# Reordered parts, larger landing rows and column halves in a fused linear-attention kernel

### Which function is being tuned?

```python
# attention, for each batch and head; D = 48, S = 768
for t in range(S):
    state = alpha[:, :, t, :, None] * state + np.einsum('bhd,bhe->bhde', k[:, :, t], v[:, :, t])
    y[:, :, t] = np.einsum('bhd,bhde->bhe', q[:, :, t], state)
x = y.transpose(0, 2, 1, 3).reshape(B, S, H * D)          # 384 features
# network 1 (384 -> 1024 -> 384)
x_prev = x shifted by one token
xk = mu_k * x + (1.0 - mu_k) * x_prev
xr = mu_r * x + (1.0 - mu_r) * x_prev
k = np.maximum(xk @ w_k, 0.0)
x2 = 1.0 / (1.0 + np.exp(-(xr @ w_r))) * (k * k @ w_v)
# network 2 (384 -> 1024 -> 384): conv_out is a convolution of h over 3 tokens, feature by feature
h = np.maximum(x2 @ w_in, 0.0)
out = (h / (1.0 + np.exp(-conv_out))) @ w_out
```

### What was edited?

A pair's two heads now take columns 0 to 63 and 64 to 127 of TensorE when the masked scores multiply `vz`: the output matmuls of the two heads have a stationary operand of 64 columns each and write different partitions of `ps_y`, and the state's matmuls for all pairs come first, with a stationary operand of 128 columns. The update's moving operand grows from 96 to 128 columns. The second head's last 16 features land on partitions 96 and up, so the features of `xT` are in another order, and the rows of `w_k`, `w_r`, `mu_k` and `mu_r` are permuted on the host. ScalarE copies `ps_y` in five pieces instead of nine, and VectorE adds two pieces (step J) onto partitions 96 to 127. Queries and keys of a chunk land as one run of 4 KB on each partition and decays in their own transfer with its own semaphore. Step E is the part of D that checks the decays on ScalarE. The lists of steps are reordered, and an activation at the start of ScalarE's program reads a Sigmoid.

```diff
 PE2 = 2 * D
+QK = 2 * NP * CH
+RAW = QK + 1 + NP * GAP
 GD, GF = DM // P, FF // P
...
-FRONT = [("R", 0), ("A1", 3), ("D", 5), ("R", 1), ("R", 2), ("A2", 3), ("G", 3), ("K", 0), ("K", 1), ("A1", 4), ("K", 2),
-         ("A2", 4), ("G", 4), ("K", 3), ("K", 4), ("A1", 5), ("K", 5), ("K", 6), ("A2", 5), ("K", 7), ("Q", 7),
+FRONT = [("R", 0), ("A1", 3), ("D", 5), ("E", 5), ("R", 1), ("R", 2), ("A2", 3), ("G", 3), ("K", 0), ("J", 3), ("K", 1), ("A1", 4), ("K", 2),
+         ("K", 3), ("A2", 4), ("G", 4), ("K", 4), ("J", 4), ("A1", 5), ("K", 5), ("K", 6), ("A2", 5), ("K", 7), ("Q", 7), ("J", 5),
...
-BACK = [("D", 0), ("V", 2), ("S", 2), ("R", 3), ("D", 1), ("R", 4), ("R", 5), ("K", 8), ("K", 9), ("A1", 0), ("K", 10),
-        ("D", 2), ("A2", 0), ("G", 0), ("K", 11), ("A1", 1), ("K", 12), ("A2", 1), ("G", 1), ("K", 13), ("A1", 2), ("K", 14),
-        ("A2", 2), ("K", 15), ("Q", 15), ("X", 0), ("X", 1), ("X", 2), ("V", 3), ("D", 3), ("G", 2), ("X", 3), ("X", 4), ("X", 5),
-        ("V", 4), ("D", 4), ("V", 5), ("S", 5)]
+BACK = [("V", 2), ("D", 0), ("E", 0), ("S", 2), ("R", 3), ("D", 1), ("E", 1), ("R", 4), ("R", 5), ("K", 8), ("K", 9), ("A1", 0), ("K", 10),
+        ("D", 2), ("E", 2), ("A2", 0), ("G", 0), ("K", 11), ("J", 0), ("A1", 1), ("K", 12), ("A2", 1), ("G", 1), ("K", 13), ("J", 1), ("A1", 2), ("K", 14),
+        ("A2", 2), ("K", 15), ("Q", 15), ("J", 2), ("X", 0), ("X", 1), ("X", 2), ("V", 3), ("D", 3), ("E", 3), ("G", 2), ("X", 3), ("X", 4), ("X", 5),
+        ("V", 4), ("D", 4), ("E", 4), ("V", 5), ("S", 5)]
...
-FIRST = [("D", 0), ("D", 1), ("A1", 0), ("D", 2), ("A2", 0), ("G", 0), ("A1", 1), ("A2", 1), ("G", 1), ("A1", 2), ("D", 3), ("A2", 2), ("G", 2),
-         ("X", 0), ("X", 1), ("X", 2), ("R", 0), ("A1", 3), ("X", 3), ("R", 1), ("X", 4), ("R", 2), ("X", 5),
-         ("D", 4), ("A2", 3), ("G", 3), ("K", 0), ("K", 1), ("A1", 4), ("K", 2), ("D", 5), *FRONT[FRONT.index(("A2", 4)):]]
+FIRST = [("D", 0), ("E", 0), ("D", 1), ("E", 1), ("A1", 0), ("D", 2), ("E", 2), ("A1", 1), ("A2", 0), ("G", 0), ("J", 0), ("A1", 2),
+         ("A2", 1), ("G", 1), ("J", 1), ("D", 3), ("A2", 2), ("G", 2), ("J", 2), ("X", 0), ("X", 1), ("X", 2), ("R", 0), ("A1", 3), ("X", 3),
+         ("R", 1), ("X", 4), ("R", 2), ("X", 5), ("E", 3), ("D", 4), ("A2", 3), ("G", 3), ("K", 0), ("E", 4), ("J", 3), ("K", 1),
+         ("A1", 4), ("K", 2), ("D", 5), ("E", 5), *FRONT[FRONT.index(("K", 3)):]]
...
-WARMING = {("D", 0): 25, ("A1", 0): 8, ("A1", 1): 4, ("A1", 2): 4, ("A2", 2): 26}
+WARMING = {("D", 0): 25, ("A1", 0): 4, ("A2", 2): 24}
...
-PIECES = [(0, 0, 96, 0, 0), (1, 0, 32, 0, 96), (1, 32, 32, 1, 0), (1, 64, 32, 1, 32),
-          (2, 0, 64, 1, 64), (2, 64, 32, 2, 0), (3, 0, 32, 2, 32), (3, 32, 32, 2, 64), (3, 64, 32, 2, 96)]
+MAIN = 32
+REST = D - MAIN
+WIDE = 2 * 64
+
+
+PIECES = [(0, 64, 0, 3, 0, 0), (64, 32, 0, 3, 64, 0), (0, 32, 3, 1, 96, 0), (64, 32, 3, 1, 96, 1), (32, 32, 3, 1, 96, 2)]
+
+
+JOINED = [(0, 3, 32, 0), (3, 1, 96, 2)]
+
+
+FEATURES = []
+for pair in range(3):
+    a, b = 2 * D * pair, 2 * D * pair + D
+    FEATURES.append([(0, a, D), (D, b + MAIN, REST), (64, b, MAIN)])
+FEATURES[0] += [(96, 6 * D, MAIN)]
+FEATURES[1] += [(96, 7 * D, MAIN)]
+FEATURES[2] += [(96, 6 * D + MAIN, REST), (96 + REST, 7 * D + MAIN, REST)]
+PARTS = sum(len(runs) for runs in FEATURES)
...
-                raw = [sb(f"raw{i}", [ROWS, 3, NP, GAP]) for i in range(3)]
-                vz = [sb(f"vz{i}", [P, NP, 3, D]) for i in range(3)]
+                raw = [sb(f"raw{i}", [ROWS, RAW]) for i in range(3)]
+                vz = [sb(f"vz{i}", [P, NP, WIDE]) for i in range(3)]
...
                 probs = [sb(f"probs{i}", [P, 2 * NP, CH]) for i in range(2)]
-                state = [sb(f"state{i}", [ROWS, NP, PE2]) for i in range(2)]
-                grown = sb("grown", [ROWS, NP, PE2])
+                state = [sb(f"state{i}", [ROWS, NP, WIDE]) for i in range(2)]
+                grown = sb("grown", [ROWS, NP, WIDE])
                 ones = sb("ones", [P, CH])
...
             consts = sem("consts")
-            raw_in = [attention(f"raw_in{i}") for i in range(3)]
+            alpha_in = [attention(f"alpha_in{i}") for i in range(3)]
+            qk_in = [attention(f"qk_in{i}") for i in range(3)]
             v_in = [attention(f"v_in{i}") for i in range(3)]
...
                             sp.wait_ge(raw0_zeros, 1)
-                        sp.dma_start(raw[i][64 * a:64 * a + D, :, :, 0:CH], qka[b, c, a]).then_inc(raw_in[i], 16)
+                        rows = slice(64 * a, 64 * a + D)
+                        sp.dma_start(alpha_rows(raw[i])[rows], qka[b, c, a, :, 2]).then_inc(alpha_in[i], 16)
+                        sp.dma_start(raw[i][rows, 0:QK], qka[b, c, a, :, 0:2].rearrange("r k p t -> r (k p t)"))\
+                          .then_inc(qk_in[i], 16)
                     hold(sp, y_done, b, NC, c - 2)
-                    sp.dma_start(vz[i][:, :, :, :], v[b, c]).then_inc(v_in[i], 16)
+                    sp.dma_start(vz[i][:, :, :], v[b, c]).then_inc(v_in[i], 16)
...
                     hold(pool, decay_done, b, NC, c + 1)
-                    nc.gpsimd.tensor_tensor(qds[:, :, 1:GAP], raw[c % 3][:, 0, :, 0:CH], qds[:, :, 1:GAP],
+                    nc.gpsimd.tensor_tensor(qds[:, :, 1:GAP], head_rows(raw[c % 3], 0), qds[:, :, 1:GAP],
                                             ALU.mult).then_inc(qd_done, 1)
...
                         hold(act, mix_done, b, NX, NX)
-                    for m, (p, r0, rows, g, q0) in enumerate(PIECES):
-                        last = nc.scalar.activation(xT[q0:q0 + rows, g, 1 + c * CH:1 + (c + 1) * CH],
-                                                    ps_y[r0:r0 + rows, p * CH:(p + 1) * CH], ACT.Copy)
-                    last.then_inc(xT_done, 1)
+                    cols = slice(1 + c * CH, 1 + (c + 1) * CH)
+                    for r0, rows, p, n, q0, g in PIECES:
+                        last = nc.scalar.activation(xT[q0:q0 + rows, g:g + n, cols],
+                                                    ps_y[r0:r0 + rows, p * CH:(p + n) * CH]
+                                                    .rearrange("r (p t) -> r p t", p=n), ACT.Copy)
+                    last.then_inc(xT_copied, 1)
...
                 if attends:
+                    nc.scalar.activation(unread[:, :], xT[:, 0, 0:1], ACT.Sigmoid)
                     act.wait_ge(bounds_done, 1)
...
                     i, total = c % 2, after[c % 2]
-                    flat = raw[c % 3][:, :, :, :].rearrange("r k p t -> r (k p t)")
-                    n = NP * GAP
-                    alphas, before = flat[:, n:2 * n], flat[:, n - 1:2 * n - 1]
-                    hold(dve, raw_in[c % 3], b, 64, 32 * (c // 3 + 1))
+                    alphas, before = raw[c % 3][:, QK + 1:RAW], raw[c % 3][:, QK:RAW - 1]
+                    hold(dve, alpha_in[c % 3], b, 64, 32 * (c // 3 + 1))
                     hold(dve, state_done, b, NC - 1, max(c - 2, 0))
...
                     hold(dve, scores_done, b, NC, c - 1)
-                    nc.vector.tensor_tensor(kd[i][:, :, :], total[:, :, 1:GAP], raw[c % 3][:, 2, :, 0:CH],
+                    hold(dve, qk_in[c % 3], b, 64, 32 * (c // 3 + 1))
+                    nc.vector.tensor_tensor(kd[i][:, :, :], total[:, :, 1:GAP], head_rows(raw[c % 3], 1),
                                             ALU.mult).then_inc(kd_done, 1)
...
                     for a in range(2):
-                        rows, cols = slice(64 * a, 64 * a + D), slice(a * D, (a + 1) * D)
-                        upd = ps_update[rows, 0:NP * PE2].rearrange("r (p e) -> r p e", p=NP)[:, :, cols]
+                        rows, cols = slice(64 * a, 64 * a + D), slice(64 * a, 64 * a + (64 if a else D))
+                        upd = ps_update[rows, 0:NP * WIDE].rearrange("r (p e) -> r p e", p=NP)[:, :, cols]
                         if c == 0:
...
                     for a in range(2):
-                        rows, cols = slice(64 * a, 64 * a + D), slice(a * D, (a + 1) * D)
+                        rows, cols = slice(64 * a, 64 * a + D), slice(64 * a, 64 * a + (64 if a else D))
                         last = nc.vector.tensor_tensor(state[(c + 1) % 2][rows, :, cols], grown[rows, :, cols],
-                                                       after[(c + 1) % 2][rows, :, 0:1].to_broadcast([D, NP, D]),
+                                                       after[(c + 1) % 2][rows, :, 0:1].to_broadcast([D, NP, 64 if a else D]),
                                                        ALU.mult)
                     last.then_inc(state_done, 1)
+
+                def join(b, c):
+                    hold(dve, xT_copied, b, NC, c + 1)
+                    cols = slice(1 + c * CH, 1 + (c + 1) * CH)
+                    for p, n, q0, g in JOINED:
+                        x = xT[q0:q0 + 32, g:g + n, cols]
+                        last = nc.vector.tensor_tensor(x, ps_y[96:P, p * CH:(p + n) * CH]
```

(65 more changed lines are left out.)

### Where does the old version spend its time?

One profiled execution on the slowest core, in us unless ns is written; L12 is line 12 of the kernel. 1 busy time (PEld: TensorE's weight loads), 2 busy tenths in 40 slices (PEclk: granted clock), 3 DMA queues, 4 the chain that ended last, 5 costly groups with the idle time before them and its releaser, 6 DMA issues.

```text
span 609.5 us, 10973 instructions
## 1 busy us (share of the span) xinstructions
PE 579.3 (95%) x3824; PEld 563.9 (93%) x3824; DVE 432.9 (71%) x663; ACT 361.4 (59%) x791; POOL 40.1 (7%) x52
## 2 busy tenths in 40 slices
PE   6998999998999998999998999999999999999993
PEld 6897899897999897999897999999999999999993
DVE  6879978678668678668678664867677767767662
ACT  3587675466575566575566565646566556655551
POOL 3106001001001001001001000000000000000000
PEclk9998999999999999999999999999999999999997
DMA  9993513505613504513501015600101202002002
GB/s 142 271 193 62 86 34 78 105 21 111 86 33 73 107 19 108 86 32 70 110 19 39 0 20 201 201 21 3 75 21 59 78 1 79 1 0 80 1 0 81
DMA packets 44439, 42.79 MB, mean 70 GB/s; under 512 B 2800, under 2 KB 39024, under 8 KB 44400
## 3 DMA queue, kind: packets, MB, share of 16 engines
q1 hardware_dynamic: 40944, 37.58, 28.1%
q10 hardware_dynamic: 3456, 4.72, 2.3%
HBM read 32.85 MB, written 9.44 MB: 69 GB/s over the span
## 4 chain that ended last, share of the span: by engine, by line
PE 41%; DVE 27%; ACT 17%; issue 8%; DVEq 0%; ACTq 0%
PE ps_mm L100 10%; PE ps_mm L102 9%; PE ps_mm L101 9%; DVE cv L817 5%; DVE gate L825 5%; DVE cv L820 5%; ACT cv L575 5%; ACT gate L581 4%; PE ps_y L956 3%; PE ps_y L957 2%; ACT h L567 2%; PE ps_y L958 2%; PE ps_scores L929 2%; DVE qd L726 2%; DVE after L716 2%
## 5 line engine op out<-in xcount | busy, mean ns | idle before, releaser
L778 DVE TENSOR_TENSOR sq<-relu 128x384 f32<-128x384 f32 x64 | 35.5, 556 | 80.1 <-ACT relu L633 79.3
L491 ACT ACTIVATE xT<-ps_y 32x128 f32<-32x128 f32 (+2 forms) x216 | 58.3, 270 | 47.7 <-PE ps_y L958 45.0
L100 PE MATMUL ps_mm<-xm_k,wk 128*128 128x384 f32 x192 | 68.5, 357 | 2.3 <-DVE xm_k L772 2.3
L102 PE MATMUL ps_mm<-xm_k,wk 128*128 128x384 f32 x192 | 65.2, 339 | 0.0
L101 PE MATMUL ps_mm<-xm_k,wk 128*128 128x384 f32 x192 | 65.0, 339 | 0.0
L100 PE MATMUL ps_mm<-sqs,wv 128*128 128x384 f32 x192 | 64.6, 336 | 0.0
L102 PE MATMUL ps_mm<-sqs,wv 128*128 128x384 f32 x192 | 64.5, 336 | 0.0
L101 PE MATMUL ps_mm<-sqs,wv 128*128 128x384 f32 x192 | 64.5, 336 | 0.0
L581 ACT ACTIVATE gate<-cv 128x768 f32<-128x768 f32 x32 | 27.1, 847 | 60.0 <-DVE cv L820 56.4
L830 DVE TENSOR_TENSOR gs<-gate,gs 128x768 fp32r<-128x768 f32 x32 | 30.7, 958 | 29.2 <-ACT gs L586 29.2
L633 ACT ACTIVATE relu<-ps_mm 128x384 f32<-128x384 f32 x64 | 31.4, 490 | 29.0 <-PE ps_mm L102 28.2
(11 more groups left out here) (135 smaller groups left out, 1597.5 us busy)
## 6 DMA issues: line engine op xcount, KB each, us to landing
raw<-in_qka SPq DMA_DIRECT2D x48, 288.0 KB, 5.8
vz<-in_v SPq DMA_DIRECT2D x24, 288.0 KB, 2.9
x_scratch<-rs ACTq DMA_DIRECT2D x24, 192.0 KB, 1.9
x<-x_scratch SPq DMA_DIRECT2D x12, 384.0 KB, 4.4
out_y<-ys SPq DMA_DIRECT2D x24, 192.0 KB, 2.1
sq_landing<-in_w_k SPq DMA_DIRECT2D x3, 512.0 KB, 8.1
stage<-in_w_in SPq DMA_DIRECT2D x3, 512.0 KB, 5.7
stage<-in_w_out SPq DMA_DIRECT2D x8, 192.0 KB, 3.8
```

The lines of the kernel that those rows point to most:

```text
L100: nc.tensor.matmul(out_ap, w_hi, x_hi, start=first, stop=False)
L102: return nc.tensor.matmul(out_ap, w_lo, x_hi, start=False, stop=last)
L491: last = nc.scalar.activation(xT[q0:q0 + rows, g, 1 + c * CH:1 + (c + 1) * CH], ps_y[r0:r0 + rows, p * CH:(p + 1) * CH], ACT.Copy)
L778: nc.vector.tensor_tensor(sq[n % 2][:, :], relu[n % 4][:, :], relu[n % 4][:, :], ALU.mult).then_inc(sq_done, 1)
```

### How long did it take before?

| What | Value |
|---|---|
| median of 3 runs (lowest to highest) | 610.42 us (609.4 to 611.26) |
| the profiled execution, its span | 611.26 us, 609.5 us |
| busy PE, PEld, DVE, ACT, POOL | 579.3, 563.9, 432.9, 361.4, 40.1 us |
| mean granted TensorE clock | 0.987 |
| PE busy in 0 to 20 us, 20 to 40 us, 40 to 61 us | 15.00, 18.03, 18.21 us |
| DMA share in the same three stretches | 0.99, 1.13, 0.58 |
| PE busy in 61 to 90, 90 to 152, 230 to 305, 305 to 345 us | 27.68 of 29, 59.09 of 62, 72.06 of 75, 38.01 of 40 us |
| largest named waits of PE | 6.0 us for DVE's `rs` (L790), 3.7 us for DVE's `probs` (L733) |
| chain that ended last | PE 41%, DVE 27%, ACT 17%, issue 8% |

### What was expected?

The prediction took TensorE to bound the changed part, busy 77.08 of 78 us per batch, as long as VectorE keeps up. Its sum was 610.4 - 11.4 (TensorE) - 1 (start) + 2 (new waits) = 600 us, between 593 and 608.

### Did it help?

Change in run time: +0.32%.

The changed kernel takes 611.51 us (median of 20 runs, 608.97 to 616.01) against 609.84 us before (20 runs, 608.15 to 611.26). The ratio is 1.0032 with a 95% interval of 1.002 to 1.0045: slower by about 1.7 us, where 10 us less were forecast. The profiled execution is one of the longer ones (613.34 us, span 611.5 us, mean granted clock 0.979); over the 20 runs that clock lies between 0.971 and 0.988, and for the kernel before, in its 21 runs beside the experiments, between 0.990 and 0.996.

A forecast was written before the change was run, and what follows sets the result against it.

The forecast's parts named there:

- a chunk's eight output matmuls: TensorE's output matmuls: if column halves overlap like the scores, 1.16 instead of 1.76 us, saving 0.60 us a chunk, 14.4 us over 24.
- The update: On TensorE: moving operand a third larger, 0.93 us becomes at most 1.24; taken as 0.15 us more, 3 us over 20 chunks.
- The state's matmuls: On TensorE: they keep their 128 moving columns and cost the same.
- the 11.4 us on TensorE: Net saving on TensorE: 14.4 us from overlapping output matmuls, less 3 us for the update.
- ScalarE's copies: Nine copies of 0.270 us become two of about 0.49 and three of 0.27: 1.8 instead of 2.4 us.
- The join: New VectorE step between the copies and the mixing, put at about 0.55 + 0.25 us.
- VectorE's extra work: Join and wider state operations on VectorE: some 0.9 us per chunk, or 5 us per batch.
- the overlap: Per batch, VectorE's busy 56 of 78 us become 62 of 75, taken to fit while VectorE keeps up with TensorE.
- 2 us allowed for new waits: Allowance added to the time because the join stands between the copies and the mixing.
- The start: Where transfers fill the first 40 us: larger runs and early decays may give back 1 us.
- the 598 us: The forecast's sum without its waits: 610.4 us less 11.4 on TensorE and 1 at the start.

### Why was the prediction wrong?

The forecast was 600 us, faster; measured were 611.51 us, slower than 609.84. The main cause is the join, VectorE's addition of two pieces of the attention output onto partitions 96 to 127: with the join left out and all else of the change kept, the kernel took 594.72 us, 0.975 of the time before. The join's 0.87 us per chunk, 20.9 us over 24 chunks, cost 16.8 us of time, more than the 14.9 us that the rest of the change had gained.

- That a chunk's eight output matmuls would overlap in the column halves and take 1.16 instead of 1.76 us was right: they took 1.09 us at the full clock. With neighbours in the same half they took 1.58 us, and the kernel 620.53. The Trainium skill, TensorEngine Tiling (Array Packing), Key Properties, says that different tiles load weights and multiply in parallel; the 1.09 against 1.58 us agree.
- The update was put at 0.15 us more per chunk and took 0.13 us more (1.06 against 0.93). The state's matmuls were put at the same cost and took 0.1 us more (0.98 us up to the next matmuls, 146.24 to 147.22, where four times 0.22 us made 0.88). With both, a chunk saved 0.44 us on TensorE, 2.91 instead of 3.35 us; the forecast had 0.45, so the 11.4 us on TensorE were about right. ScalarE's copies were put at 1.8 us and took 1.82.
- The join was put at 0.8 us and took 0.87, VectorE's extra work at 5 us a batch and came to 6.6 (73.87 against 67.26). These sizes were nearly right.
- The step that failed is the overlap: the sentence "56 of 78 us become 62 of 75, which fits", which says that VectorE does the added work while TensorE goes on, with 2 us allowed for new waits. It compared averages. A queue in fixed order has stretches without a gap, and the join was put into one: VectorE had not a pause from 195.06 us, when its scans for chunk 2 began, until the masked scores of chunk 1 were done at 203.53, and TensorE's outputs waited for those 2.37 us, where they had waited 0.89 before and waited 1.38 with the join left out. That is one place of several. TensorE's waits for VectorE's gating at tiles R 1 and R 2 were 2.9 us a lap of the batch loop with the join and 1.5 without it, and the lap was 93.93 us with it and 88.47 without. Both waits had rows in the profile before (3.7 us for `probs` and 6.0 for `rs`). The Trainium skill, TensorEngine Tiling (Array Packing), PSUM Bottleneck, warns that tiling speeds up TensorE but not the evacuation of PSUM; this trace agrees: taking out a chunk's result went from 2.52 us on ScalarE to 1.82 there and 0.87 on VectorE.
- What the forecast had no term for is the clock. In the loop TensorE ran mostly at half its clock, 1.2 of 2.4 GHz, in four stretches of 3 to 7 us behind waits for VectorE (granted clock 0.54 to 0.65), so the eight matmuls of the state took 2.07 instead of 1.16 us in two of them. With small matmuls filling TensorE's idle time the clock of the lap was 1.00 and the kernel took 608.13 us: about 3 us of the loss. With the 3.2 us of scans for chunk 2 moved behind the masked scores of chunk 1, join and all kept, the clock stayed at 1.00 too and the kernel took 606.06 us; its lap of 92.21 us is close to the 92.39 us with the fillers, so most of that gain is the clock as well.
- The start was put at 1 us less. The first scan did begin 1 us earlier (6.93 against 7.96 us). Where the batch loop begins, the changed kernel was 3.9 us ahead of the kernel before (87.09 against 90.95 us), and 7.0 us ahead with the join left out (83.95); how much of that is the start and how much the column halves was not tried.

What stays open: of the join's 16.8 us some 13 remain when the clock is held up, and 11.3 when the scans are moved. The traces show them as waits spread over the lap and as 3.1 us before the loop, but leaving out the join also frees those who wait for the join itself, the next outputs and the mixing, and no run parts the two. Nor were the reordered lists, the larger landing rows and the shorter copies undone by themselves; that none of them is the main cause follows from the 594.72 us with all of them in place. That time is 3 us below the 598 us that the forecast's sum gives without its 2 us of waits, which no run explains.

### What carries over to other kernels?

Work moved from the bound engine to one with room on average is free only where its queue has a gap at that place: look, on the timeline, for what the bound engine waits for next, and whether the receiving engine is without pause up to there. A wait that the profile before already shows, however short, can grow by the whole of what is put ahead of it (1.38 us without the 0.87 us join, 2.37 with it), and grows again as the waiting engine gets faster. Moving something else out from in front of one wait helps only in part where the queue is full in several places: moving the scans gave 5.4 us here, and left 11.3.

### What did the runs show of the hardware?

Two matmuls of 64 stationary and 128 moving columns in fp32 in different column halves overlap, but not fully: eight took 1.09 us, against 1.58 us when neighbours shared a half, a factor of 1.45. Waits of TensorE can cost more than themselves: behind the waits of 2.4 us in the batch loop its clock fell to half for 3 to 7 us, longer than the wait had lasted. The length of the last wait alone does not decide it in these runs. With neighbours in the same half, a wait of 1.89 us was followed by matmuls of the state in 1.16 us, at the full clock, yet in the same trace the clock was 0.51 from 143 to 150 us, behind a wait of 1.22 us; in the changed kernel it was 0.55 from 234.0 to 237.5 us, behind one of 1.23 us. Loads of 64 columns are shorter than those of 96 (0.137 against 0.163 us), which may be why even matmuls one after the other were faster than before; that was not tried by itself.
